# Attention pipeline: q's first part turned one step ahead, parts of 5+4 and 4+5, last copy of the turned inputs on VectorE

**Trace summary.** One profiled execution on the slowest core, in us unless ns is written; L12 is line 12 of the kernel. 1 busy time (PEld: TensorE's weight loads), 2 busy tenths in 40 slices (PEclk: granted clock), 3 DMA queues, 4 the chain that ended last, 5 costly groups with the idle time before them and its releaser, 6 DMA issues.

```text
span 837.2 us, 19414 instructions
## 1 busy us (share of the span) xinstructions
PE 816.2 (97%) x7695; PEld 752.1 (90%) x7695; DVE 410.2 (49%) x777; ACT 334.6 (40%) x791; POOL 253.2 (30%) x277
## 2 busy tenths in 40 slices
PE   7999999999999999999999999999999999999994
PEld 6899899799999899789988998999899999999994
DVE  4677777521145425524543763562484624515430
ACT  4677777411036316413622551462222523414320
POOL 4977788886000000000000000008632123114212
PEclk9999999999999999999999999999999999999998
DMA  6544442247532101101210220622521532511102
GB/s 167 137 134 135 113 113 78 68 126 51 1 76 64 38 38 54 48 13 52 65 35 38 51 64 1 212 66 78 194 75 50 187 108 95 178 40 56 56 14 73
DMA packets 36190, 67.90 MB, mean 81 GB/s; under 512 B 11400, under 2 KB 11528, under 8 KB 36136
## 3 DMA queue, kind: packets, MB, share of 16 engines
q1 hardware_dynamic: 26168, 44.90, 20.9%
q10 hardware_dynamic: 6512, 11.64, 4.8%
q0 software_dynamic: 3456, 10.62, 4.3%
HBM read 57.71 MB, written 9.45 MB: 80 GB/s over the span
## 4 chain that ended last, share of the span: by engine, by line
PE 93%; POOL 2%; issue 1%; ACT 1%; DVE 1%; POOLq 0%; DVEq 0%; ACTq 0%
PE bank L1724 24%; PE bank L1726 24%; PE bank L1725 24%; PE bank L1664 4%; PE bank L1634 4%; PE bank L1609 4%; PE bank L1619 1%; PE bank L1875 1%; PE bank L1771 1%; PE bank L1887 1%; PE bank L1597 1%; PE bank L1800 1%; PE bank L1650 1%; PE bank L1578 1%; PE bank L1795 1%
## 5 line engine op out<-in xcount | busy, mean ns | idle before, releaser
L1164 DVE SCALAR_TENSOR_TENSOR hid_lo<-bank,hid_hi 128x384 fp32r<-128x384 f32 x96 | 53.5, 558 | 212.8 <-ACT hid_hi L990 212.7
L1726 PE MATMUL bank<-uT_hi,W 128*128 128x384 f32 x384 | 129.6, 337 | 0.0
L1724 PE MATMUL bank<-uT_hi,W 128*128 128x384 f32 x384 | 129.4, 337 | 0.0
L1725 PE MATMUL bank<-uT_lo,W 128*128 128x384 f32 x384 | 128.9, 336 | 0.0
L990 ACT ACTIVATE hid_hi<-bank 128x384 fp32r<-128x384 f32 x96 | 46.9, 488 | 190.2 <-PE bank L1726 190.1
L1724 PE MATMUL bank<-W,hid_hi 128*128 128x512 f32 x288 | 113.7, 395 | 0.0
L1014 ACT ACTIVATE stage<-stage 128x512 f32<-128x512 f32 x135 | 84.6, 627 | 73.0 <-DVE stage L1195 66.5
L1726 PE MATMUL bank<-W,hid_lo 128*128 128x512 f32 x288 | 113.7, 395 | 0.0
L1725 PE MATMUL bank<-W,hid_hi 128*128 128x512 f32 x288 | 113.4, 394 | 0.0
L1195 DVE TENSOR_TENSOR stage<-rows,stage 128x512 f32<-128x512 f32 x135 | 89.0, 687 | 10.3 <-ACT stage L1014 8.5
L1724 PE MATMUL bank<-xT_hi,W 128*128 128x288 f32 x256 | 76.5, 299 | 0.7 <-DVE stage L1424 0.5
(11 more groups left out here) (280 smaller groups left out, 1577.2 us busy)
## 6 DMA issues: line engine op xcount, KB each, us to landing
raw<-in_moe_w SPq DMA_DIRECT2D x12, 1024.0 KB, 6.4
stage<-gate_rows ACTq DMA_DIRECT2D x38, 256.0 KB, 3.3
stage<-in_moe_w_ch SPq DMA_DIRECT2D x16, 512.0 KB, 4.4
qk_raw<-in_q SPq DMA_DIRECT2D x32, 144.0 KB, 3.6
vv<-in_v SPq DMA_DIRECT2D x32, 144.0 KB, 2.8
x_rows<-rows SPq DMA_DIRECT2D x6, 768.0 KB, 3.3
qk_raw<-in_k SPq DMA_DIRECT2D x30, 144.0 KB, 3.6
rows<-in_moe_w SPq DMA_DIRECT2D x3, 1024.0 KB, 5.5
```

The source lines that it names most:

```text
L1164: dve.scalar_tensor_tensor(out=hid_lo[:, n % 2], in0=bank[:, HB[n % 2], 0:TOK], scalar=0.0, in1=hid_hi[:, n % 2].bitcast(F32), op0=ALU.max ...
L1724: pe.matmul(dst, lhs_hi, rhs_hi, start=start, stop=False)
L1725: pe.matmul(dst, lhs_hi, rhs_lo, start=False, stop=False)
L1726: return pe.matmul(dst, lhs_lo, rhs_hi, start=False, stop=stop)
```

**Timings so far.**

| | before |
|---|---|
| time, median of 3 (lowest to highest) | 838.6 us (838.14 to 839.01) |
| the profiled execution: its own time, span of the trace | 839.36 us, 837.2 us |
| PE matmul busy | 816.2 us (97%) |
| VectorE, ScalarE, GpSimd busy | 410.2, 334.6, 253.2 us |
| chain that ended last | PE 93%, POOL 2%, issue, ACT and DVE 1% each |
| granted TensorE clock | 0.995 |

**Task.**

```python
def phi(x):
    proj = np.einsum('bhsd,df->bhsf', x, w_phi)
    proj = proj - np.max(np.abs(proj), axis=-1, keepdims=True)
    return np.concatenate([np.exp(proj), np.exp(-proj)], axis=-1)
q_p, k_p = phi(q), phi(k)                       # (4, 8, 576, 64) -> 128 features, 256 with both signs
kv = np.einsum('bhsf,bhsd->bhfd', k_p, v)
z = np.sum(k_p, axis=2)
num = np.einsum('bhsf,bhfd->bhsd', q_p, kv)
den = np.einsum('bhsf,bhf->bhs', q_p, z)[..., None] + 1e-06
return (num / den).astype(np.float32)
...
x = _moe_ref(x=x, **moe_kwargs)
return _moe2_ref(x=x, **moe2_kwargs)
```

**Patch.** q's first part of unit s-1 is turned at the end of step s, between turn_kv and the second transposes of the inputs, and its exponentials are taken last on ScalarE in that step. Before, this was done at the start of step s+1. The two turns stand in different columns of the banks (`q_place`: columns 4 to 7 for q, 0 to 3 for the inputs). The inputs are turned in parts of 5+4 instead of 4+5, q in parts of 4+5 instead of 5+4. The copy of the second input part moves from ScalarE to VectorE, after its last centering. ScalarE's first q exponentials wait for that copy and for the older unit's first output.

```diff
-    TT = (4, T - 4)
+    TT = (5, T - 5)
-    OT = (5, T - 5)
+    OT = (4, T - 4)
...
-        def turned(tiles):
-            return bank[:, TURN_BANK:TURN_BANK + 2, 0:tiles * HALF].rearrange("p a (t n) -> p t a n", n=HALF)
+        def turned(tiles, first=0):
+            return bank[:, TURN_BANK:TURN_BANK + 2, first * HALF:(first + tiles) * HALF]\
+                .rearrange("p a (t n) -> p t a n", n=HALF)
+
+        def q_place(g):
+            return TT[1] if g == 0 else 0
...
@@ ScalarE @@
+                def exp_q(u, g):
                     ts = tiles_of(OT, g)
                     act.wait_ge(qt_done, OUTS * u + g + 1)
+                    if g == 0 and newest:
+                        act.wait_ge(t_out, NT * s + NT)
+                    if g == 0 and older:
+                        act.wait_ge(n_done, OUTS * (u - 1) + 1)
+                    src = turned(OT[g], q_place(g))
+                    act.activation(by_half(qpT[:, 0, ts]), src, ACT.Exp)
+                    act.activation(by_half(qpT[:, 1, ts]), src, ACT.Exp, scale=-1.0).then_inc(qp_done, 1)
...
-                if older and not newest:
-                    exp_k(s - 2, par, 2)
-                    exp_q(0)
-                elif older:
-                    exp_q(0)
+                if older:
                     if is_step(s, 2):
                         exp_k(0, par, 1)
                     exp_k(s - 2, par, 2)
                 if newest:
-                    evac_T(s, 0)
+                    evac_T(s)
...
-                    exp_q(1)
+                    exp_q(s - 2, 1)
                     evac_kv()
                 if newer and not is_step(s, 1):
                     exp_k(s - 1, 1 - par, 0)
-                if newest:
-                    evac_T(s, 1)
                 if newer:
                     exp_k(s - 1, 1 - par, 0 if is_step(s, 1) else 1)
+                    exp_q(s - 1, 0)
...
@@ VectorE @@
+                def evac_T(s):
+                    dve.wait_ge(t_done, NT * s + NT)
+                    dve.tensor_copy(by_half(qkT[:, tiles_of(TT, 1)]), turned(TT[1])).then_inc(t_out, 1)
+
                 if active(units, s, 3):
                     divide(s - 3)
                 if active(units, s, 1):
                     center(0)
                     center(1)
                     center(2)
+                if active(units, s, 0):
+                    evac_T(s)
...
@@ TensorE @@
                 def transposes(s, par, g):
-                    if is_first(s) and g == 1:
-                        keep_busy(1, 1)
-                        pe.wait_ge(qk_loaded[0], 32)
                     settled(pe)
                     for t in range(TT[g]):
                         n = 2 * (tiles_of(TT, g).start + t)
+                        if is_first(s) and g == 0 and t == T // 2:
+                            keep_busy(1, 1)
+                            pe.wait_ge(qk_loaded[0], 32)
...
-                if older:
-                    if newer:
-                        pe.wait_ge(t_out, NT * s)
-                    else:
-                        pe.wait_ge(qp_done, OUTS * (s - 2))
-                    turn_q(0)
...
-                    turn_q(1)
+                    turn_q(s - 2, par, 1)
                 if newer:
                     project(2)
                 if older:
                     turn_kv()
+                    if newer:
+                        pe.wait_ge(qp_done, OUTS * (s - 2) + 2)
+                else:
+                    pe.wait_ge(t_out, NT * s + 1)
+                if newer:
+                    turn_q(s - 1, 1 - par, 0)
                 if newest:
-                    if older:
-                        pe.wait_ge(qp_done, OUTS * (s - 2) + 2)
-                    else:
-                        pe.wait_ge(t_out, NT * s + 1)
                     transposes(s, par, 1)
```

More of the change, by code:

```diff
@@ L926, in step @@
             def step(s, par, units):
[L927 to L933, removed]
+                def evac_T(s):
+                    act.wait_ge(t_done, NT * s + 1)
+                    act.activation(by_half(qkT[:, tiles_of(TT, 0)]), turned(TT[0]), ACT.Copy).then_inc(t_out, 1)
+                def exp_q(u, g):
                     ts = tiles_of(OT, g)
                     act.wait_ge(qt_done, OUTS * u + g + 1)
-                    act.activation(by_half(qpT[:, 0, ts]), turned(OT[g]), ACT.Exp)
-                    act.activation(by_half(qpT[:, 1, ts]), turned(OT[g]), ACT.Exp, scale=-1.0).then_inc(qp_done, 1)
+                    if g == 0 and newest:
[5 more added lines that the diff above has]
+                    act.activation(by_half(qpT[:, 1, ts]), src, ACT.Exp, scale=-1.0).then_inc(qp_done, 1)
                 def exp_k(u, p, g):
@@ L1611, in project, with turn_q @@
                     mm.then_inc(p_done, 1)
-                def turn_q(g):
-                    u = s - 2
+                def turn_q(u, p, g):
                     pe.wait_ge(p_out, NG * u + g + 1)
@@ L1617, in turn_q @@
                     for t in range(OT[g]):
+                        col = (q_place(g) + t) * HALF
                         for half, rr in enumerate(HALVES):
-                            mm = pe.transpose(bank[:, TURN_BANK + half, t * HALF:t * HALF + HALF],
-                                              proj[par][rr, OT[0] * g + t, :], ident[rr, rr])
+                            mm = pe.transpose(bank[:, TURN_BANK + half, col:col + HALF],
+                                              proj[p][rr, OT[0] * g + t, :], ident[rr, rr])
                     mm.then_inc(qt_done, 1)
```

**Forecast.** TensorE was taken to bound the attention step (9.22 us). Stops removed and added, -0.15 + 0.12 = -0.03 us a step, gave -0.5 us over 16 steps, plus about -0.3 us in the fill: 837.8 us, range 835.3 to 840.9 us.

**Outcome.** New time over old: 1.0043, so close to no change.

| | before | after |
|---|---|---|
| median | 838.6 us | 842.18 us |
| lowest to highest | 838.14 to 839.01 us | 840.07 to 844.58 us |
| the profiled execution: its own time, span | 839.36 us, 837.2 us | 840.07 us, 837.9 us |

The change makes the kernel slower: the ratio is 1.0043, with a 95% interval of 1.0029 to 1.0057, or 3.6 us by the medians. The spread of the five executions each is 0.9 us before and 4.5 us after; over nineteen executions beside a later experiment the kernel before spread by 3.1 us itself, so how much the spread grew is known only roughly. The profiled execution of the changed kernel is the fastest of its five, so its trace shows only a part of what the median lost (0.7 us).

A forecast was written before the change was run, and what follows sets the result against it.

The forecast's parts named there:

- the filling of the pipeline: Where the pipeline fills, the first q turn no longer stands idle: about 0.3 us gained, once.
- unloading ScalarE wins nothing: Taking the copy of the second input part off ScalarE gains nothing, as ScalarE wasn't the limit.
- Both stops that it removed: TensorE's stops ahead of the output and of the first transposes go: estimated 0.15 us a step together, in matmul time.
- both that it added: TensorE stops for q's longer exponentials, 0.1 to 0.15 us a step; the state's slack to the division nearly vanishes.
- The stop behind q's longer exponentials: q's five-tile part makes ScalarE's exponentials end about 0.22 us later; TensorE stops an estimated 0.1 to 0.15 us a step.
- The slack to the division: The state comes about 0.45 us earlier after the output, so its 0.59 us of slack behind the division nearly vanishes.
- The sum of the full step: Stops removed and added in an attention step: -0.15 + 0.12 = -0.03 us a step, -0.5 us over 16 steps.
- The way named as the strongest to a slower kernel: Division holds the state, stop for exponentials takes 0.3 us: step some 0.2 us longer, 841.8 us; chance of slower 0.27.

The follow-up runs named there:

- The execution of 843.53 us: Traced execution of the changed kernel with the first unit's inputs alone turned in parts of 4+5 again; that kernel's median was 842.28 us, ratio 1.0041.

**Why the prediction was wrong.**

The forecast was 837.8 us, most likely faster or level; the kernel became 3.6 us slower (838.6 to 842.18 us).

**What set the outcome.** The copy of the second input part, moved from ScalarE to VectorE, costs about 3 us in the first two of its sixteen uses. With the copy on VectorE in those two steps alone the kernel took 842.72 us, with it on ScalarE in those two alone 839.5 us, beside 838.41 us of the kernel before; on ScalarE throughout it took 839.14 us, beside 838.59 us. The two steps were not parted by a run; the trace points to the second, step 1. There VectorE is busy with three centerings from 8.5 to 14.1 us; the copy, ready at about 12 us, starts at 14.07 and ends at 14.75. TensorE stands for 1.42 us, ScalarE for 1.58 us, and GpSimd's sums of the first unit's keys go on (with their second sum) only at 16.84 us; GpSimd then works without a break until 33 us, and its sums release the first two outputs. Counted from TensorE's first projection, they go on after 9.30 to 9.31 us in the three traces with the copy on VectorE as the change has it, and after 7.81 us in both traces with the copy on ScalarE in these steps: its place delays them by 1.5 us.

**The step that failed** was the filling of the pipeline. The prediction gave it a gain of about 0.3 us, because the first q turn would no longer stand idle, and said of the moved copy only that unloading ScalarE wins nothing. That was read from a full step, where the copy's new place is harmless: there it ends 0.28 us before q's exponentials, which wait for it, and 0.81 us before the projections that read it begin. In step 1 VectorE, not TensorE, bounds the work, and the list of what changed had an item, a copy put at the end of VectorE's row, that was never followed in that stage. The trace of before showed it: VectorE was centering almost without a gap from 9.7 to 19 us, and TensorE's projections waited for it (1.0 us ahead of the one at 11.76 us). The gain itself was real and larger than put down: with the copy on ScalarE the sums go on 0.83 us earlier than in the kernel before (7.81 against 8.64 us behind the first projection), but that kernel is not faster (839.14 against 838.59 us); with the copy on VectorE they go on 0.67 us later.

**What the prediction had right.** Both stops that it removed are gone and both that it added are there, but the sizes were off. The stop behind q's longer exponentials is 0.25 us, estimated 0.1 to 0.15. The slack to the division, 0.59 us before, did not nearly vanish; it turned into a stop of 0.31 us: the division ends at 103.26 us by its row and the state's loads begin 0.31 us later, time that the prediction counted as slack. On the other side the rest of the step shrank by 0.53 us, by difference (0.25 and 0.31 added, less the 0.025 by which the step grew), where 0.15 us was put down. The sum of the full step was forecast at -0.03 us and measured at +0.025 (9.230 to 9.255 us), 0.3 us over eleven steps. The way named as the strongest to a slower kernel, a step longer by 0.2 us through these two stops, did not happen, though the stops did: the time that it gave, 841.8 us, came close by luck, for another reason.

**The rival that the first copy waits for k** was tested: with the first unit alone turned in the old parts of 4+5 the kernel took 842.28 us, no change. The rival that the moved copy costs in each step is refuted by the two kernels with the copy on VectorE in the first two steps alone (842.72 us) and in all but those (839.5 us).

**How the delay becomes 3 us, and what stays open.** The late sums account for 1.5 us against the copy on ScalarE, and for only 0.67 us against the kernel before; the full steps add 0.3 us. What makes the rest is not shown for the changed kernel, as no execution near its own median was traced. In the two traced executions above 842 us, of near relatives with the copy on VectorE in the first two steps, the third output came over 2 us later than in the others. TensorE's clock fell to 1.2 GHz twice while their pipeline filled, after two stops; in the six executions below 841 us it fell once. That the changed kernel's longer executions lose by a second fall is inferred from these two, and the clock is not all of it: the first projection started 0.4 and 0.6 us later in them than in the changed kernel's first trace (7.92 and 8.15 against 7.53 us). The Trainium skill (TensorE: Matmul & The Clock Gate, Part 1) states that the clock falls to 1.2 GHz when the engine has been idle. The traces agree in part: a stop of 0.9 to 2.1 us went ahead of each fall, but TensorE was at work again when the clock fell (in the changed kernel's first trace from 14.80 us, the fall just after 15.0). The Trainium skill (TensorE: Matmul & The Clock Gate, Part 1) also states that the cold stretch differs from run to run of one kernel. The traces agree: in the two traced executions of the changed kernel the state in that stretch took 2.95 and 3.23 us. How often the clock falls twice was not measured, nor why one stop brings it down and another doesn't: with the copy put ahead of the third centering in step 1 the clock fell after a stop of 0.89 us at about 7 us and not after the one of 1.58 us that ended at 15.4. That kernel took 840.78 us, not told apart from the changed kernel: the delay of the sums shrank (8.68 us behind the first projection), TensorE's stop stayed.

Not every difference between traced executions comes from the fill. From the start of the last matmul that reads `hT_hi` to the end of the program it is 13.0 to 13.4 us in five of the eight, the kernel before among them, and 13.7 to 14.3 us in the three where the granted clock fell within 3 us of that start. The execution of 843.53 us is one of these three (14.3 us, against 13.1 before).

**Why ScalarE waits for VectorE's copy at all**: q's exponentials read the same two banks as the copy, and the change lets them start only after it. The Trainium skill (PSUM — Partial Sum Buffer, "PSUM bank collisions raise a hardware error") states that two engines may not access the same bank in the same partition at once; no run here shows it, since every kernel keeps the order. The wait's price is in the trace: 1.58 us in step 1.

**What to carry to other kernels.**

A move that is free in the full step of a software pipeline has to be followed through its first steps as well, where another engine is the bottleneck: list for each moved instruction what stands ahead of it on its new engine there, and who waits for it. If only the fill is hurt, choose the engine by step: with ScalarE copying in the first two steps and VectorE in the rest the loss was gone within the measurement (839.5 us, ratio 0.9995 to 1.0019), though nothing was won over ScalarE throughout (839.14 us). A traced execution should be placed among the timed ones before its trace is read as the cause: here the trace of the slower kernel showed 0.7 of 3.6 us.

**What the runs showed of the hardware that was not expected.**

The same matmuls ran at two speeds within one start. The output of 72 matmuls took 2.32 us at 2.4 GHz and up to 3.68 us where the clock was at 1.2 GHz for most of it, in the kernel with the copy on ScalarE, where this stretch came between 33 and 37 us:

```profile
32.92 3.68 PE L1669 MATMUL bank<-kv,qpT 128*64 128x65 f32 x72
...
43.56 2.32 PE L1669 MATMUL bank<-kv,qpT 128*64 128x65 f32 x72
```

The kernel before has such a stretch too, between 23 and 28 us, and there it cost little, because its next output waited for GpSimd's sums anyway: 10.92 us from its first output to its second, against 10.95 in the changed kernel's first trace, which has no such stretch there. With the copy on ScalarE it lay between the second output and the third, which came 10.64 us apart, against 9.35 before. In these traces the price of a fall depended on whether TensorE was what the next output waited for.

A stop ahead of the last projection matmul of step 3, put down to "issue", differs between the kernels: 1.46 and 1.45 us in the two traces of the changed kernel, 0.52 us in both with the copy on ScalarE in the first two steps, 0.22 us with the first unit in parts of 4+5, 2.09 us with VectorE copying in the first two steps alone. Its cause was not tested.
